# Phase angles in three blocks of 128 channels, a four-pass gate magnitude, and weight strips split in one pass

## The diff under test

Three things change. The phase angles go through `chain` in three blocks of 128 channels instead of four of 96, there and back, with tiles `phase` and `turn` of 128 partitions x 3 blocks instead of 96 x 4; the decays stay in blocks of 96. The gate's factor 1/(1 + e)^2, where e is the small constant over the magnitude, was made by Ln, Exp, Ln, Exp and Square; now e comes from Ln and Exp, and two Squares make ((e - 0.5)^2 + 0.75)^2 = (1 - e + e^2)^2. The high and the low parts of a w_in strip and a w_out strip lie side by side in one tile, and are made by one copy and one subtraction of 768 columns instead of two each of 384.

```diff
--- before.py
+++ after.py
@@ -77,8 +77,7 @@
         def sem(name):
             return ctx.enter_context(nc.semaphore(name))
 
-        win = [sb(f"win_{n}", [P, FC, KC, P], F32R) for n in ("hi", "lo")]
-        wout = [sb(f"wout_{n}", [P, FC, E], F32R) for n in ("hi", "lo")]
+        ws = [sb(f"w_{n}", [P, FC, 2, E], F32R) for n in ("hi", "lo")]
         wraw = sb("wraw", [P, WS, 2, E])
         xs = [sb(f"x_{n}", [P, 2, KC, TOK], F32R) for n in ("hi", "lo")]
         gx, gf = sb("gx", [P, 2, TOK]), sb("gf", [P, 2, TOK])
@@ -91,16 +90,17 @@
         sq = sb("sq", [P, 2, E])
         inv, ang = sb("inv", [P, E]), sb("ang", [P, E])
         roots, sines = sb("roots", [P, E]), sb("sines", [P, E])
-        decay, phase, turn = (sb(n, [D2, HP, P]) for n in ("decay", "phase", "turn"))
+        decay = sb("decay", [D2, HP, P])
+        phase, turn = (sb(n, [P, KC, P]) for n in ("phase", "turn"))
         rot = sb("rot", [P, 2, H, 2, D])
         qd, kd = sb("qd", [D2, H, P]), sb("kd", [D2, H, P])
         scm = sb("scm", [P, H, P])
         state, stsum = sb("state", [D2, H, DP]), sb("stsum", [D2, H, DP])
         rootd, endmag = sb("rootd", [D2, 3, HP]), sb("endmag", [D2, HP])
         magd = sb("magd", [D2, 2, 2, HP])
-        ident, causal, ones = sb("ident", [P, P]), sb("causal", [P, P]), sb("ones", [D2, P])
+        ident, causal, ones = sb("ident", [P, P]), sb("causal", [P, P]), sb("ones", [P, P])
         pick = sb("pick", [D2, 2, 2, D])
-        eps, lneps, one = sb("eps", [P, 1]), sb("lneps", [P, 1]), sb("one", [P, 1])
+        lneps, half, rest = sb("lneps", [P, 1]), sb("half", [P, 1]), sb("rest", [P, 1])
         sizes, inverses = sb("sizes", [P, M]), sb("inverses", [P, M])
         fits = sb("fits", [P, 2, M])
         endmin = sb("endmin", [D2, HP])
@@ -281,8 +281,7 @@
                 act.wait_ge(w_in[n % WS], w_through(n))
                 if layer:
                     act.wait_ge(f_used, (T1 - 1) * FC + j + 1)
-                sc.copy(win[0][:, j].rearrange("p c f -> p (c f)"), wraw[:, n % WS, 0])
-                sc.copy(wout[0][:, j], wraw[:, n % WS, 1]).then_inc(w_hi, 1)
+                sc.copy(ws[0][:, j], wraw[:, n % WS]).then_inc(w_hi, 1)
 
             def from_h(n):
                 T, j = divmod(n, FC)
@@ -329,14 +328,12 @@
                 functions(LOGS)
                 act.wait_ge(sq_sum, m + 1)
                 sc.activation(sq[:, 1], sq[:, 0], ACT.Ln).then_inc(log_step, 1)
-                act.wait_ge(log_step, 4 * m + 1)
-                sc.activation(sq[:, 1], sq[:, 1], ACT.Exp, scale=0.5).then_inc(log_step, 1)
-                act.wait_ge(log_step, 4 * m + 2)
-                sc.activation(sq[:, 1], sq[:, 1], ACT.Ln, bias=eps[:]).then_inc(log_step, 1)
-                act.wait_ge(log_step, 4 * m + 3)
-                sc.activation(sq[:, 1], sq[:, 1], ACT.Exp, scale=-1.0, bias=lneps[:]).then_inc(log_step, 1)
-                act.wait_ge(log_step, 4 * m + 4)
-                sc.activation(sq[:, 1], sq[:, 1], ACT.Square, scale=-1.0, bias=one[:]).then_inc(gate_ready, 1)
+                act.wait_ge(log_step, 3 * m + 1)
+                sc.activation(sq[:, 1], sq[:, 1], ACT.Exp, scale=-0.5, bias=lneps[:]).then_inc(log_step, 1)
+                act.wait_ge(log_step, 3 * m + 2)
+                sc.activation(sq[:, 1], sq[:, 1], ACT.Square, bias=half[:]).then_inc(log_step, 1)
+                act.wait_ge(log_step, 3 * m + 3)
+                sc.activation(sq[:, 1], sq[:, 1], ACT.Square, bias=rest[:]).then_inc(gate_ready, 1)
 
             def inverse(m):
                 functions(LOGS)
@@ -449,10 +446,7 @@
             def split_w(n):
                 j = n % FC
                 dve.wait_ge(w_hi, n + 1)
-                vec.tensor_tensor(win[1][:, j].rearrange("p c f -> p (c f)"), wraw[:, n % WS, 0],
-                                  win[0][:, j].rearrange("p c f -> p (c f)").bitcast(F32), ALU.subtract)
-                vec.tensor_tensor(wout[1][:, j], wraw[:, n % WS, 1], wout[0][:, j].bitcast(F32),
-                                  ALU.subtract).then_inc(w_lo, 1)
+                vec.tensor_tensor(ws[1][:, j], wraw[:, n % WS], ws[0][:, j].bitcast(F32), ALU.subtract).then_inc(w_lo, 1)
 
             def from_h(n):
                 layer, _, size = tiles[n // FC]
@@ -513,7 +507,7 @@
                     dve.wait_ge(decay_t, m)
                     dve.wait_ge(endroot, m)
                 for p in range(HP):
-                    ins = vec.tensor_tensor_scan(decay[:, p], chain[0:D2, p * P:(p + 1) * P], ones[:], 1.0, ALU.mult,
+                    ins = vec.tensor_tensor_scan(decay[:, p], chain[0:D2, p * P:(p + 1) * P], ones[0:D2], 1.0, ALU.mult,
                                                  ALU.mult)
                 ins.then_inc(decay_ready, 1)
 
@@ -521,8 +515,8 @@
                 dve.wait_ge(angle_t, m + 1)
                 if m:
                     dve.wait_ge(phase_ready, m)
-                for p in range(HP):
-                    ins = vec.tensor_tensor_scan(phase[:, p], chain[0:D2, p * P:(p + 1) * P], ones[:],
+                for p in range(KC):
+                    ins = vec.tensor_tensor_scan(phase[:, p], chain[:, p * P:(p + 1) * P], ones[:],
                                                  0.0 if first(m) else turn[:, p, P - 1:P], ALU.add, ALU.mult)
                 ins.then_inc(scan_ready, 1)
                 dve.wait_ge(scan_ready, m + 1)
@@ -677,9 +671,9 @@
             gp.affine_select(out=pick[:], in_=pick[:], compare_op=ALU.not_equal, fill=-0.5, base=0,
                              pattern=[[-D, 2], [0, 2], [-1, D]], channel_multiplier=1).then_inc(const_ready, 1)
             gp.memset(ones[:], 1.0).then_inc(const_ready, 1)
-            gp.memset(eps[:], MAG_EPS).then_inc(const_ready, 1)
             gp.memset(lneps[:], math.log(MAG_EPS)).then_inc(const_ready, 1)
-            gp.memset(one[:], 1.0).then_inc(const_ready, 1)
+            gp.memset(half[:], -0.5).then_inc(const_ready, 1)
+            gp.memset(rest[:], 0.75).then_inc(const_ready, 1)
             gp.memset(endmin[:], 1.0).then_inc(const_ready, 1)
 
 
@@ -699,7 +693,7 @@
                     pe.wait_ge(g_full, n - 1)
                 for i in range(KC * len(PARTS)):
                     kc, (hi, lo) = i // len(PARTS), PARTS[i % len(PARTS)]
-                    ins = mm(ph[n % 2][:, 0:size], win[hi][:, j, kc], xs[lo][:, T % 2, kc, 0:size], start=i == 0,
+                    ins = mm(ph[n % 2][:, 0:size], ws[hi][:, j, 0, kc * P:(kc + 1) * P], xs[lo][:, T % 2, kc, 0:size], start=i == 0,
                              stop=i == KC * len(PARTS) - 1)
                 ins.then_inc(h_made, 1)
 
@@ -714,7 +708,7 @@
                     pe.wait_ge(x_lo, M)
                 for m in range(TB if layer else KC):
                     for i, (hi, lo) in enumerate(PARTS):
-                        g, w = gs[lo][:, n % 2, 0:size], wout[hi][:, j]
+                        g, w = gs[lo][:, n % 2, 0:size], ws[hi][:, j, 1]
                         s = slice(m * P, (m + 1) * P)
                         o, lhs, rhs = (accs[m][:, 0:E], g[:, s], w) if layer else (acc[m][:, 0:size], w[:, s], g)
                         ins = mm(o, lhs, rhs, start=j == 0 and i == 0, stop=j == FC - 1 and i == 2)
@@ -731,8 +725,8 @@
             def angles_across(m):
                 pe.wait_ge(angle_ready, m + 1)
                 pe.wait_ge(decay_ready, m + 1)
-                for p in range(HP):
-                    ins = tr(chain[0:D2, p * P:(p + 1) * P], ang[:, p * D2:(p + 1) * D2], ident[:])
+                for p in range(KC):
+                    ins = tr(chain[:, p * P:(p + 1) * P], ang[:, p * P:(p + 1) * P], ident[:])
                 ins.then_inc(angle_t, 1)
 
             def decay_back(m):
@@ -748,8 +742,8 @@
             def phase_back(m):
                 pe.wait_ge(phase_ready, m + 1)
                 pe.wait_ge(scaled, m + 1)
-                for p in range(HP):
-                    ins = tr(chain[:, p * D2:(p + 1) * D2], turn[:, p], ident[0:D2, 0:D2])
+                for p in range(KC):
+                    ins = tr(chain[:, p * P:(p + 1) * P], turn[:, p], ident[:])
                 ins.then_inc(phase_t, 1)
 
             def columns(m, i):
```

## The computation

```python
mag = np.sqrt(a_re * a_re + a_im * a_im)
scale = np.minimum(mag, 0.999) / (mag + 1e-06)
a_re_n, a_im_n = (a_re * scale, a_im * scale)
for t in range(S):
    new_re = ar * S_re - ai * S_im
    new_im = ar * S_im + ai * S_re
    kv = np.einsum('bhd,bhe->bhde', k[:, :, t], v[:, :, t])
    S_re, S_im = (new_re + kv, new_im)
    y[:, :, t] = np.einsum('bhd,bhde->bhe', q[:, :, t], S_re)
x = y.transpose(0, 2, 1, 3).reshape(B * S, H * D)      # 3072 x 384
h = x @ moe_w_in;  x = np.maximum(0.01 * h, h) @ moe_w_out
h = x @ moe2_w_in; out = np.where(h > 0, h, exp(min(h, 0)) - 1) @ moe2_w_out
```

## Where the time went without the edit

| what | value |
|---|---|
| time, median of 3 runs | 1082.45 us (1082.26 to 1083.61) |
| time of the profiled execution | 1079.82 us |
| span of the profiled execution | 1078.0 us |
| mean granted TensorE clock | 0.992 |
| busy: PE, PEld, DVE, ACT | 1026.5, 919.0, 697.0, 597.8 us |
| chain of waits, share of the span: PE, DVE, ACT, issue | 88%, 6%, 3%, 1% |

### One profiled run, no edit

The page is one execution under the profiler, slowest core; times in us unless marked ns, Lnnn a source line. Parts: engine busy times, 40 slices in busy tenths (PEclk is TensorE's granted clock), DMA queues, the critical chain, the costliest instruction groups (busy, mean ns, idle before and its releaser), DMA issues.

```text
span 1078.0 us, 18324 instructions
## 1 busy us (share of the span) xinstructions
PE 1026.5 (95%) x7014; PEld 919.0 (85%) x7014; DVE 697.0 (65%) x1382; ACT 597.8 (55%) x1151; POOL 2.8 (0%) x17
## 2 busy tenths in 40 slices
PE   1779999999999999999999999999999999999995
PEld 1668899998888888888888899999999999998995
DVE  5899998887777777887753366545445454454442
ACT  7888888877667777776452266423333233332321
POOL 1000000000000000000000000000000000000000
PEclk9989999999999999999999999999999999999998
DMA  6554432323223222321010053101010010100000
GB/s 111 122 120 105 80 67 42 56 54 58 38 38 67 37 38 39 84 42 23 2 37 2 2 175 127 42 1 59 1 43 18 1 59 1 54 6 1 30 1 32
DMA packets 176013, 51.57 MB, mean 48 GB/s; under 512 B 151472, under 2 KB 172080, under 8 KB 175920
## 3 DMA queue, kind: packets, MB, share of 16 engines
q1 hardware_dynamic: 175920, 50.35, 21.5%
HBM read 40.89 MB, written 9.44 MB: 47 GB/s over the span
## 4 chain that ended last, share of the span: by engine, by line
PE 88%; DVE 6%; ACT 3%; issue 1%; DMA 0%; POOL 0%; SPq 0%; DVEq 0%; POOLq 0%; ACTq 0%
PE ph L702 36%; PE acc L720 31%; PE even L720 5%; PE odd L808 2%; PE even L776 2%; PE odd L776 2%; PE even L768 2%; PE odd L768 2%; PE chain L728 1%; PE even L787 1%; PE chain L752 1%; PE even L796 1%; PE chain L735 1%; PE even L791 1%; PE even L800 1%
## 5 line engine op out<-in xcount | busy, mean ns | idle before, releaser
L702 PE MATMUL ph<-x_hi,win_hi 128*128 128x512 f32 (+2 forms) x624 | 239.6, 384 | 1.6 <-DVE x_lo L603 1.6
L473 DVE TENSOR_TENSOR g_lo<-gf,g_hi 128x512 fp32r<-128x512 f32 (+2 forms) x208 | 134.6, 647 | 164.5 <-ACT g_hi L303 164.4
L702 PE MATMUL ph<-x_hi,win_lo 128*128 128x512 f32 (+2 forms) x624 | 235.3, 377 | 0.0
L702 PE MATMUL ph<-x_lo,win_hi 128*128 128x512 f32 (+2 forms) x624 | 234.7, 376 | 0.0
L303 ACT CAST g_hi<-gf 128x512 fp32r<-128x512 f32 (+2 forms) x208 | 122.0, 586 | 170.5 <-PE even L720 128.7
L295 ACT ACTIVATE gx<-ph 128x512 f32<-128x512 f32 (+2 forms) x208 | 117.4, 565 | 141.7 <-PE ph L702 141.5
L702 PEld LDWEIGHTS ph<-x_hi,win_hi 128*128 128x128 f32 x624 | 117.7, 189 | 21.2 <-issue 4.5
L702 PEld LDWEIGHTS ph<-x_hi,win_lo 128*128 128x128 f32 x624 | 117.4, 188 | 19.8
L702 PEld LDWEIGHTS ph<-x_lo,win_hi 128*128 128x128 f32 x624 | 117.6, 188 | 15.5
L720 PE MATMUL acc<-g_hi,wout_hi 128*128 128x512 f32 (+2 forms) x336 | 126.5, 377 | 0.7 <-DVE g_lo L473 0.7
L720 PE MATMUL acc<-g_hi,wout_lo 128*128 128x512 f32 (+2 forms) x336 | 121.1, 360 | 0.0
(11 more groups left out here) (130 smaller groups left out, 1604.4 us busy)
## 6 DMA issues: line engine op xcount, KB each, us to landing
wraw<-in_moe_w_out SPq DMA_DIRECT2D x32, 192.0 KB
gate<-in_a_re SPq DMA_DIRECT2D x24, 192.0 KB, 3.1
gate<-in_a_im SPq DMA_DIRECT2D x24, 192.0 KB, 3.5
qk<-in_q SPq DMA_DIRECT2D x24, 192.0 KB, 3.1
qk<-in_k SPq DMA_DIRECT2D x24, 192.0 KB, 3.8
rot<-hidden SPq DMA_DIRECT2D x6, 768.0 KB, 5.8
out<-res SPq DMA_DIRECT2D x6, 768.0 KB, 4.3
vs<-in_v SPq DMA_DIRECT2D x24, 128.0 KB, 4.1
```

Of the source, the lines that this page charges most:

```text
L473: vec.tensor_tensor(gs[1][:, n % 2, 0:size], gf[:, n % 2, 0:size], gs[0][:, n % 2, 0:size].bitcast(F32), ALU.subtract).then_inc(g_lo, 1)
L702: ins = mm(ph[n % 2][:, 0:size], win[hi][:, j, kc], xs[lo][:, T % 2, kc, 0:size], start=i == 0, stop=i == KC * len(PARTS) - 1)
```

## Forecast, written ahead of the run

TensorE's queue was taken to bound the kernel from about 216 us, nearly full VectorE often before. Terms of 5.3 (VectorE), 0.7 (ScalarE) and 1.8 us (TensorE) sum to 7.8 us off 1082.45; predicted 1075.0 us, range 1070.0 to 1080.0.

## On the chip

Run time went down by 0.7%.

| | before | after |
|---|---|---|
| median time | 1082.36 us (1081.72 to 1083.61, 4 runs) | 1074.85 us (1073.96 to 1075.96, 4 runs) |
| ratio to before | | 0.993, 95% interval 0.9913 to 0.9947 |
| time of the profiled execution | 1079.82 us | 1074.73 us |
| its span and mean granted TensorE clock | 1078.0 us, 0.992 | 1073.0 us, 0.985 |
| busy PE, DVE, ACT | 1026.5, 697.0, 597.8 us | 1024.8, 681.4, 582.9 us |

The kernel is 7.5 us faster by the medians (5.7 to 9.4 us by the interval). The two spans differ by 5.0 us only, for a reason that matters in what follows: the profiled execution of the kernel before was a quick one of its kind (1079.82 against a median of 1082.36 us) and had a mean granted clock of 0.992, and that of the kernel after was an ordinary one, at 0.985.

What follows compares the result with a forecast made beforehand.

Steps and rivals of the forecast that it cites:

- the gain has two places: Before about 216 us TensorE often waits for nearly full VectorE; afterwards only what leaves TensorE's own queue shortens the time.
- VectorE's time: First 140 us, about eight chunks: 8 x 0.8 plus 16 x 0.15, 8.8 us less VectorE work.
- 60%: First 140 us: share of the 8.8 us of VectorE work counted as lying on the path, 5.3 us.
- TensorE's term: TensorE's own part: three angle transposes instead of four, 0.11 us less per chunk, 1.8 us in about 16 chunks.
- The way back: Return of the phases on TensorE: four times 96 columns become three times 128, the same number, giving nothing.
- The gate's pass: ScalarE, partly in the first chunks' serial chain: one 0.615 us pass less per chunk; ScalarE's passes add about 0.7 us.
- their VectorE part: Weight splits in layer 0: one 768-column pass instead of two of 0.549 us, 0.15 us less, sixteen times.
- The slower case that was feared: Early VectorE work only shifts collisions, or the clock rises later, and longer operations add waits: about 1086 us; slower, chance 0.05.
- TensorE's clock coming up later: First 140 us: an alternative condition of the slower case of about 1086 us, beside TensorE's items starting no earlier.

## Looking back

### Why the prediction was right

The forecast was 1075.0 us (its sum, 7.8 us off 1082.45 us, gives 1074.65 us), and 1074.85 us were measured. Its steps, one by one:

The main cause is VectorE's work in the early chunks, taken out mostly by the three-block angles. In the first 150 us or so VectorE is the last to end for much of the time, and the angles' scans and turns are 0.72 us a chunk shorter. It was shown by putting about as much back. With two unused scans a chunk in chunks 0 to 7 alone, 7.2 us of VectorE time, the kernel was 4.0 us faster than before (2.6 to 5.4) instead of 7.5 us. With the same scans in chunks 8 to 23 alone, over 14 us, it was 6.9 us faster, no difference that can be measured.

That the gain has two places, VectorE's in the early part and TensorE's own queue later, held. From the seventeenth item of layer 0 to the end of attention the kernel before took 408.62 us and the kernel after 406.44 us. With the angles alone changed it was 406.44 us too; with the splits alone or the gate alone it stayed at 408.62 us.

The sizes, term by term:

- VectorE's time was put at 8.8 us in the first 140 us, of which 60%, 5.3 us, on the path. The operations' lengths give 8 x 0.72 + 16 x 0.15 = 8.2 us. The 60% was a guess from the busy time (51.25 of 54 us). Of the 7.2 us of added scans about one half came back by the medians and 4.7 us, 65%, by the trace, so 60% is neither confirmed nor refuted; for 8.2 us it means 4 to 5.3 us.
- TensorE's term was put at 1.8 us, one 0.11 us transpose fewer in 16 chunks. Transposing the first block of the angles twice in the kernel after gave back 1.79 us of that stretch. The way back, from four times 96 columns to three times 128, was said to give nothing; it takes 0.25 instead of 0.28 us and brought the other 0.39 us of 2.18.
- The gate's pass was put at 0.7 us, at the start. Changed alone it brought 1.7 us (0.8 to 2.7), so it was undersized: in the kernel before the gate's passes are links of the chain of waits in four of the early chunks, at 8, 31, 71 and 132 us, and not in the first alone.
- The splits alone brought 1.4 us (0.4 to 2.3); their VectorE part was put at 60% of 2.4 us, 1.4 us. ScalarE's copies, about 3 us shorter in sum, had no term, and the run doesn't separate the two.

The angles alone brought 4.1 us, and the three parts together 4.1 + 1.4 + 1.7 = 7.2 us, against 7.5 us for the whole change. They add up as far as intervals of 0.9 to 1.4 us to either side of each can tell.

The slower case that was feared was put at 1086 us without a sum behind it. One of its conditions, TensorE's clock coming up later, occurred in part: in the traces the mean granted clock was 0.985 after and 0.992 before, and in the kernel after TensorE ran at the lower of its two levels from 50 to 65 us. A lead of 3.8 us shrank to 0.7 us at one point and was back at 3.05 us by the seventeenth item. Another trace that does the same work up to there was 0.88 us further ahead. The kernel before has such stretches too, worth 1.5 to 2.7 us between its runs at about 0.987 and at about 0.992, so they make single executions slower and not the change.

That the sum came so close is in part luck. VectorE's share was a guess that the runs bound to between one half and two thirds, the gate's pass and the way back were put too low, ScalarE's copies were left out, and the interval of the measured gain, 5.7 to 9.4 us, is wide beside the 7.8 us of the sum.

### What to carry to other kernels

Find the stretches with different limits first, and price each removed microsecond by its stretch: here 7.2 us of VectorE time counted by a half to two thirds in the first 150 us, 14 us counted nothing later, and 0.11 us of TensorE's queue counted in full in every chunk of the part that TensorE fills. Count the blocks that an operation needs: the same 384 channels in three blocks of 128 partitions instead of four of 96 shorten everything that runs along the free axis, and here no single scan or transpose got longer for it (a scan 0.458 us on 96 partitions, 0.462 us on 128). For differences of a few us, compare milestones within the trace as well as medians; from the seventeenth item of layer 0 to the end of attention, four kernels with the three-block angles, whose profiled executions lasted from 1073.8 to 1078.7 us, agreed to 0.02 us. And don't take a row of the granted clock alone for TensorE's speed: compare the lengths of the same instructions.

### What the runs showed of the hardware

The kernel before took 1079.88 to 1084.12 us in 23 runs. Much of such scatter arises in the first 70 us, where TensorE works with gaps and its granted clock falls to the lower level for stretches of a different length each time. The traces suggest it: the profiled execution with the splits alone changed lasted 2.5 us longer than that of the kernel before (1082.30 against 1079.82 us), although that change makes the kernel faster; it was 2.64 us late when layer 0 began, and 2.09 us late at its seventeenth item. In the kernel after the clock stayed at the lower level although TensorE was busy 7.42 of the 10 us from 50 to 60 us, and 5.00 of the next 5 us.

In the first 40 to 50 us the granted clock reads 1.00, but the instructions of TensorE have the lengths of the lower level: sixteen state matmuls took 2.52 us at 44 us in the kernel before, 2.51 us at a granted 0.50 in the kernel after, and 1.33 us later on.

The Trainium skill says on its page "TensorE: Matmul & The Clock Gate", in Part 1, of the start of a kernel that the same kernel can show a different number of matmuls at the lower clock from run to run, and that this ramp costs a typical kernel under 1%. The runs show as much for stretches in mid-kernel: they vary, and 1.5 to 2.7 us of 1080 lie between groups of runs of the same kernel.

A scan's cost does not depend on the partitions it covers (0.458 us on 96, 0.462 us on 128), but it does on its start value: 0.402 us with a constant, 0.462 us with one read from a tile.
